# Attention over channels and two MLPs: a finer opening of the score stage, with the squares of q made and summed in groups

## What was changed

The opening of the score stage is cut into three chunks of one tile and five of two (before: one of one and four of two); the eight chunks stand for the former five and one of four. Squares of q are made by ScalarE for groups of the opening's chunks, once the casts of a later chunk are done, and VectorE adds them by groups, behind still later chunks. From the ninth chunk on every chunk is its own group. TensorE now waits for k's rest and q's high part separately from q's rest, and does both gram products of a tile before its rest products. WARM goes from 10 to 8, the filler products move from chunk 0 to chunk 2, and the first three q loads are issued by ScalarE's queue in place of two.

```diff
-    FIRST = [1, 2, 2, 2, 2]
+    FIRST = [1, 1, 1, 2, 2, 2, 2, 2]
+    SQUARED_WITH = [[0, 1, 2], [3, 4], [5, 6], [7]]
+    SQUARED_AFTER = [2, 5, 6, 8]
+    ADDED_AFTER = [3, 5, 7, 8]
...
-    WARM = 10
-    FILLERS = (3,)
-    BY_ACT = 2
-    WIN_AT = len(FIRST) + 1
+    WARM = 8
+    FILLERS = {2: 3}
+    BY_ACT = 3
+    WIN_AT = len(FIRST)
...
-                if c >= SQUARES:
-                    act.wait_ge(sums_updated, c - SQUARES + 1)
-                nc.scalar.activation(q_sq[c % SQUARES][:, 0:n, :], tiles_of(q_raw, c),
-                                     ACT.Square).then_inc(squared, 1)
+
+            def squares(g):
+                if g >= SQUARES:
+                    act.wait_ge(sums_updated, g - SQUARES + 1)
+                nc.scalar.activation(q_sq[g % SQUARES][:, 0:group_tokens[g], :],
+                                     tiles_of_group(q_raw, g), ACT.Square).then_inc(squared, 1)
...
             for c, n in enumerate(chunk_tokens):
                 chunk(c, n)
+                for g in range(GROUPED):
+                    if squared_after[g] == c:
+                        squares(g)
...
             for c, n in enumerate(chunk_tokens):
                 chunk(c, n)
+                for g in range(GROUPED):
+                    if added_after[g] == c:
+                        add_squares(g)
...
             for c, n in enumerate(chunk_tokens[0:CHUNKS - HELD]):
-                if c == 0:
-                    pe.wait_ge(pair_cut, 1)
-                else:
-                    pe.wait_ge(chunk_cut, c + 1)
+                pe.wait_ge(pair_cut, c + 1)
+                if c:
+                    pe.wait_ge(q_hi_ready, c)
                 for t in range(n):
-                    with_gram(c, t, 0, False)
-                    if c == 0:
-                        with_gram(c, t, 1, False)
-                        pe.wait_ge(chunk_cut, 1)
-                    last = score_rest(c, t, 0, False)
-                    if c:
-                        with_gram(c, t, 1, False)
-                    last = score_rest(c, t, 1, False)
+                    for m in range(CT):
+                        with_gram(c, t, m, False)
+                    if t == 0:
+                        pe.wait_ge(chunk_cut, c + 1)
+                    for m in range(CT):
+                        last = score_rest(c, t, m, False)
                 last.then_inc(chunk_used, 1)
-                if c < len(FILLERS):
+                if c in FILLERS:
                     keep_busy(FILLERS[c], ones)
```

More of the change, by code:

```diff
@@ L63, in overwritten, with overwritten_groups @@
         return sum(at <= last for at in chunk_at)
+    groups = SQUARED_WITH + [[c] for c in range(len(FIRST), CHUNKS)]
+    squared_after = SQUARED_AFTER + list(range(len(FIRST), CHUNKS))
+    added_after = ADDED_AFTER + list(range(len(FIRST), CHUNKS))
+    group_tokens = [sum(chunk_tokens[c] for c in g) for g in groups]
+    GROUPED = len(groups)
+    def overwritten_groups(c):
+        return sum(g[0] < overwritten(c) for g in groups)
     assert all(placed(c) + n <= RAW_TILES for c, n in enumerate(chunk_tokens))
@@ L283, in tiles_of, with tiles_of_group @@
             return raw[:, placed(c):placed(c) + chunk_tokens[c], :]
+        def tiles_of_group(raw, g):
+            at = placed(groups[g][0])
+            return raw[:, at:at + group_tokens[g], :]
         def split_channels(nat):
@@ L312, in _ @@
                     sp.wait_ge(chunk_cut, overwritten(c))
-                    sp.wait_ge(squared, overwritten(c))
+                    sp.wait_ge(squared, overwritten_groups(c))
                 sp.dma_start(tiles_of(k_raw, c), k_v[:, t0:t0 + n, :])\
@@ L345, in _ @@
             sp.wait_ge(chunk_cut, CHUNKS)
-            sp.wait_ge(squared, CHUNKS)
+            sp.wait_ge(squared, GROUPED)
             load_halves(gate_raw, w_gate, gate_loaded)
@@ L641, in _ @@
             nc.vector.memset(sums, 0.0).then_inc(sums_zero, 1)
-            total = q_sq[(CHUNKS - 2) % SQUARES]
+            total = q_sq[(GROUPED - 2) % SQUARES]
             assert chunk_tokens[CHUNKS - 2] == CH and chunk_tokens[CHUNKS - 1] == 2
@@ L651, in chunk @@
                 dve.wait_ge(k_hi_ready, c + 1)
-                cut_k = nc.vector.tensor_tensor(
+                nc.vector.tensor_tensor(
                     k_part(part, n, 1), split_channels(tiles_of(k_raw, c)),
-                    k_part(part, n, 0).bitcast(F32), ALU.subtract)
-                if c == 0:
-                    cut_k.then_inc(pair_cut, 1)
-                else:
+                    k_part(part, n, 0).bitcast(F32), ALU.subtract).then_inc(pair_cut, 1)
+                if c:
                     dve.wait_ge(q_hi_ready, c)
@@ L661, in chunk, with add_squares @@
                     .then_inc(chunk_cut, 1)
-                if c == 0:
+            def add_squares(g):
+                if g == 0:
                     dve.wait_ge(sums_zero, 1)
                 else:
[L665 to L670, removed]
+                    dve.wait_ge(sums_updated, g)
+                n, square = group_tokens[g], q_sq[g % SQUARES]
+                if g < GROUPED - 1:
+                    dve.wait_ge(squared, g + 1)
+                    out = total if g == GROUPED - 2 else sums
                     nc.vector.tensor_tensor(out[:, 0:n, :], sums[:, 0:n, :], square[:, 0:n, :],
@@ L678, in chunk @@
                     dve.wait_ge(sums_halved, 1)
-                    dve.wait_ge(squared, c + 1)
+                    dve.wait_ge(squared, g + 1)
                     step(nc.vector.tensor_tensor(total[:, 0:2, :], total[:, 0:2, :],
@@ L923, in _ @@
             pe.wait_ge(totals_ready, 1)
-            totals = q_sq[(CHUNKS - 2) % SQUARES]
+            totals = q_sq[(GROUPED - 2) % SQUARES]
             for m in range(CT):
```

## The program it belongs to

```python
qn = q / (norm(q, axis=tokens) + 1e-6)       # q, k, v: 6016 tokens x 256 channels, f32
kn = k / (norm(k, axis=tokens) + 1e-6)
s = kn.T @ qn / tau                          # 256 x 256, a sum over all tokens
a = exp(s - s.max(-1)); a /= a.sum(-1) + 1e-9
x = v @ a
h = x @ w_in                                 # 256 -> 2048
x = (h * clip(h + 3, 0, 6) / 6) @ w_out      # 2048 -> 256
g = x @ w_gate                               # 256 -> 1536
out = (g * sigmoid(g) * (x @ w_val)) @ w_out2
```

## The kernel as it stood

| what | value |
|---|---|
| median of 3 runs | 1159.88 us (1159.37 to 1159.95) |
| profiled execution, own time | 1159.2 us |
| its span in the trace | 1157.4 us |
| PE busy, share of the span | 1151.7 us, 100% |
| VectorE (DVE) busy | 570.7 us, 49% |
| ScalarE (ACT) busy | 498.3 us, 43% |
| DMA share, first three slices of 40 (29 us each) | 9, 9, 4 tenths |
| granted TensorE clock | full in all 40 slices |

### Profiler output for the unedited kernel

One profiled execution on the slowest core, in us unless ns is written; L12 is line 12 of the kernel. 1 busy time (PEld: TensorE's weight loads), 2 busy tenths in 40 slices (PEclk: granted clock), 3 DMA queues, 4 the chain that ended last, 5 costly groups with the idle time before them and its releaser, 6 DMA issues.

```text
span 1157.4 us, 14415 instructions
## 1 busy us (share of the span) xinstructions
PE 1151.7 (100%) x5262; PEld 968.4 (84%) x5262; DVE 570.7 (49%) x848; ACT 498.3 (43%) x827; POOL 45.6 (4%) x44
## 2 busy tenths in 40 slices
PE   9999999999999999999999999999999999999998
PEld 8888888888888888888888888888888888888998
DVE  8866345345435535535534544543543553553443
ACT  8876334334424424433523433443442442442442
POOL 0264100000000000000000000000000000000000
PEclk9999999999999999999999999999999999999999
DMA  9940000000001001001000000000100100000000
GB/s 362 332 98 1 1 19 19 1 18 18 0 0 36 0 0 36 0 0 36 0 0 18 18 0 18 18 0 0 36 0 0 32 0 0 19 1 1 19 1 14
DMA packets 59545, 33.90 MB, mean 29 GB/s; under 512 B 50560, under 2 KB 54400, under 8 KB 59520
## 3 DMA queue, kind: packets, MB, share of 16 engines
q1 hardware_dynamic: 58432, 32.97, 10.3%
q10 hardware_dynamic: 1088, 0.59, 0.2%
HBM read 27.39 MB, written 6.16 MB: 29 GB/s over the span
## 4 chain that ended last, share of the span: by engine, by line
PE 95%; DVE 3%; issue 1%; DMA 0%; ACT 0%; SPq 0%; DVEq 0%; ACTq 0%
PE ps L979 55%; PE pair L1013 22%; PE y L1013 16%; DVE parts L652 1%; DVE pair L671 1%; DVE parts L659 1%; PE pair L960 0%; PE y L960 0%; DMA k_raw<-in_k 0%; PE y L1035 0%; PE ps L1068 0%; PE pair L1035 0%; DVE q_sq L671 0%; ACT score L499 0%; ACT parts L440 0%
## 5 line engine op out<-in xcount | busy, mean ns | idle before, releaser
L580 ACT ACTIVATE act_hi<-act_full 128x512 fp32r<-128x512 f32 (+1 forms) x336 | 209.4, 623 | 348.3 <-DVE act_full L798 204.2
L775 DVE TENSOR_TENSOR act_lo<-act_full,act_hi 128x512 fp32r<-128x512 f32 (+1 forms) x336 | 232.6, 692 | 232.5 <-ACT act_hi L580 232.5
L798 DVE TENSOR_TENSOR act_full<-factor,ps 128x512 f32<-128x512 f32 (+1 forms) x144 | 97.4, 676 | 227.2 <-PE ps L979 226.0
L786 DVE SCALAR_TENSOR_TENSOR act_full<-factor,ps 128x512 f32<-128x512 f32 (+1 forms) x192 | 129.3, 674 | 103.4 <-ACT factor L561 102.3
L561 ACT ACTIVATE factor<-ps 128x512 f32<-128x512 f32 (+1 forms) x192 | 113.2, 589 | 141.0 <-PE ps L979 140.9
L979 PE MATMUL ps<-vt_hi,eff_hi 128*128 128x512 f32 (+1 forms) x384 | 147.7, 385 | 0.0
L979 PE MATMUL ps<-vt_hi,eff_lo 128*128 128x512 f32 (+1 forms) x384 | 147.7, 385 | 0.0
L1013 PE MATMUL pair<-act_hi,mid_hi 128*128 128x512 f32 (+1 forms) x380 | 146.3, 385 | 0.0
L1013 PE MATMUL pair<-act_hi,mid_lo 128*128 128x512 f32 (+1 forms) x380 | 146.3, 385 | 0.0
L571 ACT ACTIVATE factor<-ps 128x512 f32<-128x512 f32 (+1 forms) x144 | 84.6, 588 | 142.5 <-PE ps L979 141.2
L979 PE MATMUL ps<-vt_lo,eff_hi 128*128 128x512 f32 (+1 forms) x384 | 145.7, 384 | 0.0
(11 more groups left out here) (139 smaller groups left out, 1307.0 us busy)
## 6 DMA issues: line engine op xcount, KB each, us to landing
v_nat<-in_v SPq DMA_DIRECT2D x44, 128.0 KB, 3.0
out<-y_nat SPq DMA_DIRECT2D x44, 128.0 KB, 2.7
k_raw<-in_k SPq DMA_DIRECT2D x9, 512.0 KB, 8.8
q_raw<-in_q SPq DMA_DIRECT2D x9, 512.0 KB, 9.7
win_raw<-in_moe_w_in SPq DMA_DIRECT2D x8, 256.0 KB, 9.9
mid_raw<-in_moe_w_out SPq DMA_DIRECT2D x4, 512.0 KB, 8.5
gate_raw<-in_moe_w_gate SPq DMA_DIRECT2D x2, 768.0 KB, 9.3
val_raw<-in_moe_w_val SPq DMA_DIRECT2D x2, 768.0 KB, 6.8
```

The lines of the kernel that those rows point to most:

```text
L580: nc.scalar.activation(act_hi[:, slot, 0:w], act_full[t % 2][:, 0:w], ACT.Copy)\
L775: nc.vector.tensor_tensor(act_lo[:, slot, 0:w], act_full[t % 2][:, 0:w], act_hi[:, slot, 0:w].bitcast(F32), ALU.subtract)\
L786: nc.vector.scalar_tensor_tensor(act_full[t % 2][:, 0:w], factor[:, 0:w], 1.0, H[bank_of(b)][:, 0:w], ALU.min, ALU.mult)\
L798: nc.vector.tensor_tensor(act_full[t % 2][:, 0:w], factor[:, 0:w], H[bank_of(b + 1)][:, 0:w], ALU.mult)\
```

## Forecast, written ahead of the run

TensorE and VectorE were taken as balanced in the score stage, so both must end earlier. VectorE's 0.87 + 0.14 - 0.07, with a start perhaps 0.1 earlier, gave about 0.8 us later, counted as 0.5: 1160.4 us, range 1158.4 to 1161.9.

## Timing with the edit

Change in run time: +0.15%.

The changed kernel takes 1161.30 us (median of 22 runs, 1160.85 to 1162.37), the kernel before 1159.43 us beside it (22 runs, 1159.18 to 1160.26). The ratio is 1.0015 with an interval of 1.0010 to 1.0021: slower by 1.87 us, 0.15%. The profiled execution took 1161.44 us, with a span of 1159.6 us against 1157.4 before.

The account below looks back on a forecast made before the run.

Parts of the forecast that it names:

- an earlier TensorE wins nothing while VectorE does not end earlier: Score stage: time is won only if both engines end earlier; TensorE then waits for the sums with what it gained.
- the 1.1 forecast: Opening: TensorE's second tile starts at about 6.4 us instead of 7.56, some 1.1 us earlier, 0.5 of it expected lost again.
- the first three tiles' sum becomes a debt: Opening, VectorE: the squares of tiles 0 to 2, formerly summed by tile 3's cut, still have to be summed, 0.87 us.
- 0.87 + 0.14 - 0.07 = 0.94 us: VectorE's opening: 0.87 us for the sum of tiles 0 to 2, 0.14 added by finer cuts, 0.07 given back by grouped sums.
- perhaps 0.1 earlier: Opening: VectorE's start on tile 3, at 7.40 us in the kernel before, comes perhaps 0.1 us earlier.
- the same bytes must land first: Opening: tile 3's k cast already starts when its load lands, 6.70 us; after the change the same bytes must land first.
- 0.8 us of delay would count as 0.5: End of score stage: VectorE ends about 0.8 us later, of which 0.5 us was counted in the kernel's time.
- Some of that 0.8 may be hidden: After VectorE's sums: part of its 0.8 us delay may be hidden where it waits, so 0.5 was counted.

## Review

### Why the prediction was right, and where its size was off

**The main cause.** The kernel is slower because VectorE, which sets the end of the score stage, begins its last sum of squares 2.17 us later (48.30 against 46.13 us) and everything behind it takes the same 1111.3 us. Most of that is the grouping of squares and sums: with the groups undone and all else kept, the kernel took 1159.96 us instead of 1161.30. The one-tile loads are the second cause: with two-tile loads alone put back it took 1160.65, and with both put back 1159.62 against 1159.30 for the kernel before, which the interval (0.9992 to 1.0010) doesn't separate. The two shares overlap: one by one they give back 1.34 and 0.65 us, together 1.68, and once the grouping is undone the loads give back only 0.34 us more.

**The number, and what luck had in it.** The forecast was 1160.4 us, 0.5 above the 1159.88 that three runs of the kernel before had given; 22 runs put the kernel before at 1159.43. So the change was forecast at 0.5 us and measured at 1.87, nearly four times as much, and the base that was 0.45 too high brought the forecast time closer to the measured one. The direction and the reason held; that the measured time lies in the range owes much to the range's width of 3.5 us.

**That an earlier TensorE wins nothing while VectorE does not end earlier: right.** The forecast said that both engines must end earlier, that VectorE would not, and that TensorE's earlier start would be spent in waiting. TensorE began its second tile 1.90 us earlier (5.66 against 7.56), more than the 1.1 forecast; some 0.6 of that is only the filler products' move behind tile 2, and by tile 3 the lead was 0.25 us (9.29 against 9.54). It kept none of it: the transposes of the exponentials, at the end of the stage, came 2.15 us later. With TensorE's part of the change alone (shorter warm-up, finer waits, gram products first) the kernel took 1159.38 us, the time of before. That an earlier VectorE alone would win nothing either, no run shows: in none does VectorE end earlier than before.

**That the first three tiles' sum becomes a debt: right, with its size.** It was put at 0.87 us, and it took 0.87 us (9.76 to 10.63), at a time when VectorE had no idle time, while 1.39 and 0.83 us of idle time lay ahead of it. The whole of the order of VectorE's work (this sum, the finer cuts, less what grouped sums save) was put at 0.87 + 0.14 - 0.07 = 0.94 us and measured 1.03 from its first cut of tile 3 on. One part that was left out shows in the rows: two sums back to back took 1.86 us (19.98 to 21.84), 0.13 more than 0.60 and 1.13 for two sums between other work, because the second waits for the first to finish (it begins at 20.70, when the first, of 0.70 us, is done).

**That VectorE would begin tile 3 "perhaps 0.1 earlier": wrong, and this is the step that mis-sized the result.** It began 1.15 us later (8.55 against 7.40). The argument was that the same bytes must land first. But they do not land in the same time. Issuing a load of one tile takes as long as one of two (four k loads, three of them of one tile, in 1.82 us, against three, two of them of two tiles, in 1.35: 0.45 each), so by about 2.1 us 768 KB had been asked for instead of 1,024 (six one-tile loads of 128 KB, against two of one tile and three of two), and from 4 to 5.5 us the DMA engines moved 209 GB/s with a share of 0.73 where the kernel before moved 346 with 0.97. Tile 2's k landed at 6.5 us, where the kernel before had tiles 1 and 2 at 4.8. That the 256 KB not yet asked for are the reason is argued, not shown: from 2.61 us on SyncE's queue asks for 256 KB every 0.47 us in either kernel, more than the DMA engines move in that time, and with the same one-tile loads tile 2's k landed at 5.4 us in one of four profiles, at 6.05 in another and at 6.5 in two. And the forecast overlooked that ScalarE squares all three tiles (0.73 us) right in front of tile 3's cast. With those squares moved behind that cast VectorE began 0.62 us earlier; with two-tile loads 0.72 us earlier.

On this point the Trainium skill (DMA: Bandwidth & Descriptors, section "Issuing engines are not separate DMA queues") says that issuing from several engines saves only the sequencer's time to start a DMA, usually small beside the DMA itself. No run here changes the issuing engine alone, so the first half is not tested. On the second half the trace agrees if the DMA is taken from issue to landing: 0.45 us beside 3.0 us, the median of the three one-tile loads of k. By the engines' throughput it is not small at this size: the 365 GB/s of the kernel before from 4 to 8 us move 128 KB in 0.36 us.

**That 0.8 us of delay would count as 0.5: wrong.** "Some of that 0.8 may be hidden" had no row behind it. In eight profiles the span behind VectorE's last sum is 1111.27 to 1111.34 us: nothing is hidden. With a start 1.15 later, an order that costs 1.03 and no discount, the sum gives 2.18 us, against 2.2 between the profiled spans. The medians differ by 1.87: the profiled execution of the kernel before (1159.2) was 0.2 us below its median, that of the changed kernel (1161.44) 0.1 above.

**What stays open.** How the cost of grouping divides between the groups: with only the group of tiles 0 to 2 undone the kernel took 1160.81 us, 0.85 above the kernel without groups. Its profile shows VectorE standing for ScalarE's later squares and casts and its last sum 0.39 us later than without groups (47.30 against 46.91), but it is of an execution 0.46 us faster than the median, and that rest is not explained. Open too is why tile 2's k landed anywhere from 5.4 to 6.5 us with the same loads; a part of what the kernel without groups gains may be its earlier landing.

### What to carry to other kernels

Where two engines end a stage together, ask of every moved instruction whether it leaves idle time or enters it on both: here sums left the idle time that an engine has while the first loads arrive, and were paid in full later. Cutting the first loads finer brought the second tile's k 0.6 us sooner here (cast at 4.24 against 4.80 us) and the third tile's 1.7 us later (6.50 against 4.80), while a load of one tile cost its queue the same 0.45 us to issue as one of two; ask for each tile by itself when it will land, and which engine stands until then. And when a late engine is put right, look which other engine it then waits for: with the squares and sums of tiles 0 to 2 alone put back into the opening, VectorE was on time and met a wait for later squares that had been invisible.

### What the runs showed of the hardware that had not been expected

In the opening from 4 to 8 us the four profiles with one-tile loads of tiles 1 and 2 show 305, 307, 312 and 323 GB/s, the four with two-tile loads 365, 375, 378 and 383: the size of the first loads is visible in the rate of the whole opening.

The first tile's products on TensorE ran at one of two paces with the same program ahead of them. In the kernel with only the squares of tiles 0 to 2 moved behind a later cast a product of 256 columns took 0.21 us (5.54 to 5.75), 1.2 columns per ns, the lower of the two clock levels (1.2 GHz); in the changed kernel 0.11 to 0.12 (5.19 to 5.30), the higher (2.4 GHz). In both the engine had run the same 16 products of ones from 1.00 us on. The granted clock reads 1.00 in both stretches. It did not matter for the end here (behind VectorE's last sum both take 1111.3 us), and no run shows what chooses.
